# Gate logits of four units in one group of matmuls with the gate weights stationary

### Which function is being tuned?

```python
# x: (4608, 512), from attention
h = x @ w_in                              # (4608, 1024)
e = np.exp(h - h.max(-1, keepdims=True))
sm = e / (e.sum(-1, keepdims=True) + 1e-09)
solu = h * sm
mu = solu.mean(-1); var = ((solu - mu) ** 2).mean(-1)
x2 = ((solu - mu) / np.sqrt(var + 1e-06) * g_ln) @ w_out     # (4608, 512)
# mixture of experts, E = 8
logits = x2 @ w_gate                      # (4608, 8)
e_idx = argmax(logits)
gate_w = softmax(logits)[e_idx]
eom = sigmoid(x2 @ w_output_gate)         # (4608, 8)
out[t] = gate_w * eom[t, e_idx] * (relu(x2[t] @ w1[e]) @ w2[e])
```

### What was edited?

The logits of four units are made together, in the second step of a loop round. The gate weights, padded to 32 columns, are the stationary operand, and the transposed rows x2T of unit g the moving one. Unit g's result goes to partitions 32g to 32g+31 of one tile, LT. ScalarE copies it and one transpose gives the logits of four units with tokens on partitions. The per-unit logits and their copies are gone. The output rows are transposed into T1 in the following step, ahead of the transposes of the probabilities, and VectorE's copy of them goes ahead of its product with the exponentials. To free memory for four x2T, the exponentials are written in place into `cen`, and the square with its row sum is made in two halves, so that GpSimd has one addition more per unit.

```diff
-        x2T = sb("x2T", [P, KD, P], f32)
-        wg = sb("wg", [P, KD, 2 * NE], f32)
+        x2T0 = sb("x2T0", [P, DM], f32)
+        wg = sb("wg", [P, KD, GC], f32)                    # GC = 32
...
+        x2T = [x.rearrange("p (k t) -> p k t", k=KD) for x in (x2T0[:, :], xg1[:, :], spare[:, 0:DM], spare[:, DM:])]
+        lt = spare[:, 0:P]
+        squares = spare[:, DM:]
-        LG = L_ps[:, 0:2 * NE]
+        LT = L_ps[:, 256:256 + P]
+        LG = L_ps[:, 256 + P:]
... TensorE, step
+                later = has(-2) and not (isinstance(c, int) and c == 0)
+                if u == 2 and later:
+                    rank(c)
                 if has(-2):
-                    pe.wait_ge(x2T_ev, s - 1)
-                    at_least(pe, lg_ev, s - 2)
-                    if u == 3 and later:
-                        pe.wait_ge(rt_rec, c)
-                    for kk in range(KD):
-                        i = pe.matmul(LG, x2T[:, kk, :], wg[:, kk, :], start=(kk == 0), stop=(kk == KD - 1))
-                    i.then_inc(lg_done, 1)
+                    pe.wait_ge(x2_ev, s - 1)
+                    pe.wait_ge(dl1_ev, s if has(-1) else NT)
+                    at_least(pe, x2T_ev, s - 2)
+                    transposed(T1, [x2[u % 2][:, kk * P:(kk + 1) * P] for kk in range(KD)], ident[:, :]).then_inc(x2_tp, 1)
...
                         products(Y_ps, (dh, dl), DM, lambda part, c0: wts(1, part, 1, c0, HALF), kk, kk == 0, False)
+                if u == 1 and later:
+                    logits(c)
                 if has(2):
...
                 if has(0):
                     pe.wait_ge(cen_done, s + 1)
+                    if has(-2):
+                        pe.wait_ge(x2T_ev, s - 1)
                     transposed(T1, [cen[:, HALF + i * P:HALF + (i + 1) * P] for i in range(4)], ident[:, :]).then_inc(th1_tp, 1)
...
-                if has(-1):
-                    pe.wait_ge(x2_ev, s)
-                    transposed(T0, [x2[(u + 1) % 2][:, kk * P:(kk + 1) * P] for kk in range(KD)], ident[:, :]).then_inc(x2_tp, 1)
+                if u == 1 and later:
+                    pe.wait_ge(lt_ev, c)
+                    pe.transpose(LG, lt, ident[:, :]).then_inc(lg_tp, 1)
+
+            def logits(c):
+                pe.wait_ge(x2T_ev, c * UN)
+                at_least(pe, rt_rec, c - 1)
+                at_least(pe, lt_ev, c - 1)
+                for kk in range(KD):
+                    for g in range(UN):
+                        i = pe.matmul(LT[g * GC:(g + 1) * GC, :], wg[:, kk, :], x2T[g][:, kk, :], start=(kk == 0), stop=(kk == KD - 1))
+                i.then_inc(lt_done, 1)
             def rank(c):
-                pe.wait_ge(rt_oh, c)
+                pe.wait_ge(rt_ogs, c)
... ScalarE, step
-                    act.activation(eh[:, :], H_ps[:, :], ACT.Exp, bias=nmax_h[:, 0:1], accum_out=sum_e[:, 0:1]).then_inc(exp_h, 1)
+                    act.activation(cen[:, :], H_ps[:, :], ACT.Exp, bias=nmax_h[:, 0:1], accum_out=sum_e[:, 0:1]).then_inc(exp_h, 1)
...
-                    act.activation(eh[:, :], cen[:, :], ACT.Square, accum_out=sumsq[:, 0:1]).then_inc(sq_done, 1)
+                    if has(-2):
+                        at_least(act, lt_done, c if u >= 1 else c - 1)
+                    act.activation(squares, cen[:, 0:HALF], ACT.Square, accum_out=sumsq[:, 0:1]).then_inc(sq_half, 1)
+                    act.wait_ge(sq_half, s + 1)
+                    act.activation(squares, cen[:, HALF:], ACT.Square, accum_out=sumsq[:, 1:2]).then_inc(sq_done, 1)
+                if u == 1 and has(-2) and not (isinstance(c, int) and c == 0):
+                    act.wait_ge(lt_done, c)
+                    copy(lt, LT, lt_ev)
... VectorE, step
+                if has(-2):
+                    dve.wait_ge(x2_tp, s - 1)
+                    at_least(dve, lg_tp, c if u >= 2 else c - 1)
+                    dve.wait_ge(sq_done, s if has(-1) else NT)
+                    dve.tensor_copy(x2T[(u + 2) % 4], quad(T1)).then_inc(x2T_ev, 1)
                 if has(0):
                     dve.wait_ge(exp_h, s + 1)
-                    dve.scalar_tensor_tensor(cen[:, :], H_ps[:, :], 1.0, eh[:, :], ALU.mult, ALU.mult, accum_out=sum_t[:, 0:1]).then_inc(he_done, 1)
+                    dve.scalar_tensor_tensor(cen[:, :], H_ps[:, :], 1.0, cen[:, :], ALU.mult, ALU.mult, accum_out=sum_t[:, 0:1]).then_inc(he_done, 1)
...
-                if has(-2):
-                    dve.wait_ge(lg_done, s - 1)
-                    dve.tensor_copy(lg[:, (u + 2) % 4, :], LG).then_inc(lg_ev, 1)
...
-                if has(-1):
-                    dve.wait_ge(x2_tp, s)
-                    at_least(dve, lg_done, s - 1)
-                    dve.tensor_copy(x2T[:, :, :], quad(T0)).then_inc(x2T_ev, 1)
... VectorE, choices: reads LG in PSUM
-                dve.wait_ge(lg_ev, c * UN)
-                L, O = lg[:, :, 0:NE], lg[:, :, NE:]
+                dve.wait_ge(lg_tp, c)
+                both = LG.rearrange("p (u e) -> p u e", u=UN)
+                L, O = both[:, :, 0:NE], both[:, :, NE:2 * NE]
... GpSimd, per unit
-                pool.tensor_tensor(var[:, 0:1], sumsq[:, 0:1], rden[:, 0:1], ALU.mult).then_inc(rstd_chain, 1)
+                pool.tensor_tensor(var[:, 0:1], sumsq[:, 0:1], sumsq[:, 1:2], ALU.add).then_inc(rstd_chain, 1)
+                pool.tensor_tensor(var[:, 0:1], var[:, 0:1], rden[:, 0:1], ALU.mult).then_inc(rstd_chain, 1)
```

More of the change, by code:

```diff
@@ L26 @@
 PW = WC // PIECES
+GC = P // UN
 RING = 8
@@ L84, in build @@
         raw = stage[:, 4:6, :, :]
-        eh = blocks[:, 6, :]
+        spare = blocks[:, 6, :]
         prob = sb("prob", [P, H, CH], f32)
@@ L106, in build @@
         nmean = sb("nmean", [P, 1], f32)
-        sumsq = sb("sumsq", [P, 1], f32)
+        sumsq = sb("sumsq", [P, 2], f32)
         den = sb("den", [P, 1], f32)
@@ L118, in build @@
         srec = sb("srec", [P, H], f32)
-        lg = sb("lg", [P, UN, 2 * NE], f32)
         r_mx = sb("r_mx", [P, UN], f32)
@@ L207, in build @@
         xh_ev, xl_ev, mm1_done, hmax, exp_h, he_done = sems("xh_ev xl_ev mm1_done hmax exp_h he_done")
-        nmean_d, den_d, rden_d, cen_done, sq_done, rstd_chain, xs_done = sems("nmean_d den_d rden_d cen_done sq_done rstd_chain xs_done")
+        nmean_d, den_d, rden_d, cen_done, sq_half, sq_done, rstd_chain, xs_done = sems("nmean_d den_d rden_d cen_done sq_half sq_done rstd_chain xs_done")
         th0_tp, th1_tp, dh0_ev, dh1_ev, dl0_ev, dl1_ev = sems("th0_tp th1_tp dh0_ev dh1_ev dl0_ev dl1_ev")
-        mm2_done, x2_ev, x2_tp, x2T_ev, lg_done, lg_ev = sems("mm2_done x2_ev x2_tp x2T_ev lg_done lg_ev")
+        mm2_done, x2_ev, x2_tp, x2T_ev, lt_done, lt_ev, lg_tp = sems("mm2_done x2_ev x2_tp x2T_ev lt_done lt_ev lg_tp")
         rt_first, rt_d, rt_oh, rt_ogs, rt_ex, rt_eg = sems("rt_first rt_d rt_oh rt_ogs rt_ex rt_eg")
@@ L253, in slot_steps @@
             return last
-        staged = [x[:, :].rearrange("p (l n) -> p l n", l=2) for x in (eh, cen)] + [raw[:, b, :, :] for b in range(2)]
+        staged = [x[:, :].rearrange("p (l n) -> p l n", l=2) for x in (spare, cen)] + [raw[:, b, :, :] for b in range(2)]
         HIGH_PIECES = {(-2, "exp"): range(0, 2), (-1, "x"): range(2, 4), (0, "begin"): range(4, 6), (0, "x"): range(6, PIECES)}
@@ L447, in step @@
                     i.then_inc(mm1_done, 1)
+                later = has(-2) and not (isinstance(c, int) and c == 0)
+                if u == 2 and later:
+                    rank(c)
                 if has(-2):
-                    later = not (isinstance(c, int) and c == 0)
-                    if u == 2 and later:
-                        rank(c)
-                    pe.wait_ge(x2T_ev, s - 1)
-                    at_least(pe, lg_ev, s - 2)
-                    if u == 3 and later:
-                        pe.wait_ge(rt_rec, c)
-                    for kk in range(KD):
-                        i = pe.matmul(LG, x2T[:, kk, :], wg[:, kk, :], start=(kk == 0), stop=(kk == KD - 1))
-                    i.then_inc(lg_done, 1)
+                    pe.wait_ge(x2_ev, s - 1)
+                    pe.wait_ge(dl1_ev, s if has(-1) else NT)
+                    at_least(pe, x2T_ev, s - 2)
+                    transposed(T1, [x2[u % 2][:, kk * P:(kk + 1) * P] for kk in range(KD)], ident[:, :]).then_inc(x2_tp, 1)
                 if has(1):
                     pe.wait_ge(norm, s + 2)
-                    at_least(pe, x2T_ev, s - 1)
                     transposed(T0, [prob[:, 2 * r:2 * r + 2, :].rearrange("p a c -> p (a c)") for r in range(4)], ident[:, :]).then_inc(pt_tp, 1)
@@ L472, in step @@
                         products(Y_ps, (dh, dl), DM, lambda part, c0: wts(1, part, 1, c0, HALF), kk, kk == 0, False)
+                if u == 1 and later:
+                    logits(c)
                 if has(2):
                     pe.wait_ge(ld_qk[b], (c * 2 + u // 2 + 2) * 48)
-                    pe.wait_ge(zeroed, 3)
+                    pe.wait_ge(zeroed, 4)
                     at_least(pe, ssub, s + 2)
@@ L560, in _ @@
```

(28 more changed lines are left out.)

### What does the profiler show before the change?

How to read it: one execution, slowest core, us unless ns; L and a number is a source line. 1 busy time by engine, 2 the same in 40 slices (tenths; PEclk the granted TensorE clock), 3 DMA queues, 4 the chain that set the end, 5 groups by cost and what they waited for, 6 DMA issues and landing times.

```text
span 1145.5 us, 22549 instructions
## 1 busy us (share of the span) xinstructions
PE 1080.0 (94%) x6180; PEld 896.5 (78%) x6181; DVE 585.1 (51%) x1217; ACT 382.1 (33%) x644; POOL 216.4 (19%) x375
## 2 busy tenths in 40 slices
PE   4899999999999999999992999999999999999695
PEld 3688888888888888888882888888888888888584
DVE  6866767666675767666654333424333332332420
ACT  3433334333333334333330333324333332342321
POOL 2443211202120211202122011111111111111110
PEclk9899999999999999999996999999999999999898
DMA  7541232212221132212001444332423242142000
GB/s 225 183 139 59 62 74 73 63 47 74 73 62 62 60 73 73 64 46 74 29 19 47 120 131 128 126 119 80 124 92 125 77 136 84 54 137 75 28 30 28
DMA packets 57270, 96.70 MB, mean 84 GB/s; under 512 B 15759, under 2 KB 15887, under 8 KB 57233
## 3 DMA queue, kind: packets, MB, share of 16 engines
q1 hardware_dynamic: 47168, 75.60, 21.7%
q0 software_dynamic: 7968, 20.61, 6.1%
q10 hardware_dynamic: 2096, 0.04, 0.1%
HBM read 76.66 MB, written 20.60 MB: 85 GB/s over the span
## 4 chain that ended last, share of the span: by engine, by line
PE 91%; DVE 2%; DMA 2%; issue 1%; ACT 1%; SPq 0%; POOL 0%; ACTq 0%; DVEq 0%; POOLq 0%
PE Y_ps L431 37%; PE H_ps L431 36%; PE T L423 6%; PE S_ps L480 3%; PE X_ps L490 3%; PE L_ps L458 3%; PE X_ps L423 2%; PE S_ps L423 2%; DMA stage<-in_k 1%; ACT x L623 1%; DVE wx L684 1%; DMA stage<-in_moe_w_out 0%; DMA prob<-x_rows,slot_rec 0%; DVE dl L684 0%; POOL route_table L1010 0%
## 5 line engine op out<-in xcount | busy, mean ns | idle before, releaser
L431 PE MATMUL Y_ps<-wx,dh 128*128 (+1 forms) x1216 | 386.3, 399 | 2.7 <-DVE dl L684 2.6
L431 PE MATMUL H_ps<-wx,xh 128*128 (+1 forms) x1216 | 336.5, 399 | 12.2 <-DVE wx L684 8.7
L431 PEld LDWEIGHTS H_ps<-wx,xh 128*128 128x128 f32 x1216 | 225.0, 190 | 57.6 <-issue 11.8
L431 PEld LDWEIGHTS Y_ps<-wx,dh 128*128 128x128 f32 x1216 | 220.1, 188 | 49.5 <-issue 8.1
L431 PE MATMUL Y_ps<-wx,dl 128*128 (+1 forms) x608 | 238.2, 392 | 0.0
L431 PE MATMUL H_ps<-wx,xl 128*128 (+1 forms) x608 | 188.7, 392 | 0.0
L684 DVE TENSOR_TENSOR wx<-stage,wx (+1 forms) x63 | 76.6, 1225 | 156.9 <-ACT wx L637 156.3
L431 PEld LDWEIGHTS H_ps<-wx,xl 128*128 128x128 f32 x608 | 115.0, 189 | 25.1
L431 PEld LDWEIGHTS Y_ps<-wx,dl 128*128 128x128 f32 x608 | 114.1, 188 | 25.4
L564 ACT ACTIVATE stage<-T 64x512 f32<-64x512 f32 x36 | 21.3, 592 | 206.7 <-PE T L423 167.4
L716 DVE TENSOR_REDUCE nmax_h<-H_ps 128x1 f32<-128x1024 f32 x36 | 44.1, 1224 | 86.1 <-PE H_ps L431 86.1
(11 more groups left out here) (161 smaller groups left out, 1252.7 us busy)
## 6 DMA issues: line engine op xcount, KB each, us to landing
stage<-in_moe_w SPq DMA_DIRECT2D x128, 256.0 KB, 3.0
stage<-in_q SPq DMA_DIRECT2D x36, 256.0 KB, 2.9
stage<-in_k SPq DMA_DIRECT2D x72, 128.0 KB, 3.1
stage<-in_v SPq DMA_DIRECT2D x36, 256.0 KB, 3.2
x_rows<-x SPq DMA_DIRECT2D x36, 256.0 KB, 2.0
stage<-in_moe_w_out SPq DMA_DIRECT2D x4, 512.0 KB, 3.9
stage<-in_moe_w_in SPq DMA_DIRECT2D x3, 512.0 KB, 8.5
slot_rec<-route_table SPq DMA_DIRECT2D x40, 2.0 KB, 1.6
```

The lines of the kernel that those rows point to most:

```text
L431: i = pe.matmul(acc[:, c0:c0 + HALF], x[:, kk, :], w(part, kk * cols + c0), start=first and x is hi and part == 0, stop=last and x is lo)
```

### What were the times without the change?

| | |
|---|---|
| median of 3 executions | 1148.81 us (1148.08 to 6159.94) |
| the profiled execution's own time | 1147.24 us |
| its span in the profile | 1145.5 us |
| granted TensorE clock, mean | 0.979 |
| busy: TensorE matmul / weight load | 1080.0 us (94%) / 896.5 us (78%) |
| busy: VectorE / ScalarE / GpSimd | 585.1 us (51%) / 382.1 us (33%) / 216.4 us (19%) |
| share of the chain that ended last, TensorE | 91% |
| of it, L_ps at line 458 (logits) | 3% |

### Faster or slower?

New time over old: 0.9736, so faster.

The changed kernel takes 1117.85 us (median of four executions, 1117.23 to 1118.34). Its ratio to the kernel before is 0.9736, interval 0.9721 to 0.9750. Run again later beside the last experiments it took 1117.62 us, ratio 0.9724 (0.9708 to 0.9740). It is 2.7% faster. The forecast was 1129 us in a range from 1120 to 1140: the direction was right, the gain is 31 us where 19 us were forecast, and the time lies outside the range.

A forecast was written before the change was run, and what follows sets the result against it. TensorE was taken to bound the first stage's 36 steps. From 1148.8 us, minus 37 (1.02 a step), plus 17 for nine gate groups, plus 1 for the drain, gave 1130; it predicted 1129 us, between 1120 and 1140.

The forecast's parts named there:

- The grouped logits: First stage, TensorE, once in four steps: 32 added passes 1.6 us, with transpose and shape changes 1.85, nine times, 17 us.
- the case of full overlap: Grouped gate matmuls: four column groups overlap twice as well as the scores' two, 32 passes 0.95 us, kernel 1124 us.
- The logits of one unit: First stage, every step: eight matmuls moving only 16 columns hold TensorE 0.80 us, which is removed.
- The wait for ScalarE's eviction: End of each step: output transposes stand 0.28 us behind ScalarE's scaled eviction; made later, 0.22 us of it is saved.
- The drain: After the first stage: two more passes through ScalarE and TensorE before the choices, 1 us longer.
- The claim that VectorE and ScalarE have slack: First stage: VectorE idles 3.77 us before its row maximum, so moved copy and second half-square go unseen by TensorE.
- The way to a slower kernel: Grouped gate matmuls: no overlap of small column groups, 0.16 us a pass, 32 passes 5.1 us, kernel about 1161 us.

The follow-up runs named there:

- the last experiments: The changed kernel with ranking operands (triangle, ones, one-hot choices) in bf16, 1114.48 us; the same with the grouped gate matmuls behind the attention output, 1114.06 us.

### Why the forecast had the right sign and too small a gain

The changed kernel is faster because TensorE, which works 94% of the time, has 3.5 us less to do or wait for in every four steps: a round went from 64.35 to 60.82 us. The main cause is the grouping: alone it took 2.4 us off a round and 18 us off the kernel, because the 32 passes of four units (an fp32 product is two passes) run in four column groups side by side and hold TensorE for 1.01 us. The forecast was 4 x 1.02 - 1.85 = 2.2 us a round: 1.35 for the grouping, measured 2.31 to 2.36, and 0.88 for moving the output transposes, measured 1.17 to 1.22. It got the place and the direction of each term right, and missed the size of all three in the same direction.

- **The grouped logits, forecast 1.6 us and 1.85 with the last transpose and the turns, measured 1.01 and 1.24.** This is the step that failed most, 0.6 us a round or about 5 us of the 11 that are missing. The forecast took the rate of the attention scores, 0.058 us a pass, and then a value between it and full overlap. But the scores alternate two column groups, and their 0.058 is half of 0.11, the time from one pass to the next in one group. With four groups the set takes eight passes of one group, 8 x 0.11 = 0.9 us. The forecast had this number as the case of full overlap and did not believe it. Making the 16 matmuls twice added 0.87 us to the step; making them group by group added 1.32 us to it and 11 us to the kernel, in pairs 0.45 us and 4 us.
- **The logits of one unit, forecast 0.80 us a step, measured 0.84 to 0.91.** At their own place they cost 0.84 to 0.88 us (the kernel before against the one with grouped logits and the transposes at the old place); with logits by unit, put between two other products, and everything else as in the changed kernel a step takes 15.71 instead of 14.80 us. The 0.80 was the time from the first matmul of the logits to the first of the next kind. It leaves out what the turn between two kinds of matmul costs the neighbour: the transposes behind the logits held TensorE for 0.39 us, and for 0.35 behind other transposes. That is 0.2 to 0.4 us a round, 2 to 4 us in all.
- **The wait for ScalarE's eviction, forecast 0.22 us a step, measured 0.28 and about 0.35 in an ordinary step.** The profile showed 0.28 us of idle weight loading, and the forecast cut it since loads run ahead of matmuls. Nothing of it was hidden: with the transposes put back at the end of the step the stretch from the last transposes of the centred rows to the next H is 1.08 us, and in the changed kernel the same work takes 0.80 in its two places. Over a round the move is worth 1.17 us, 0.3 more than forecast, 2.5 us in all.
- **The drain, forecast 1 us longer, measured unchanged** (20.5 and 20.4 us from the last row maximum to the last ranking). One copy and one transpose were added and the copies of single logits went; what each is worth there was not measured.
- **The claim that VectorE and ScalarE have slack** was read from VectorE's idle 3.8 us ahead of its row maximum in one step. In the other steps of a round that idle time was 3.60, 2.17 and 0.79 us, and it does not say when the copy is needed: the gate group waits for the copy, not the row maximum. The claim holds for the square and for the copy in three steps of four. In the step with the gate group there is none: the copy ends at 348.50 us and the group starts at 348.75. With a second copy and a second square in every step, TensorE waited for the copy and each such step was 0.74 us longer, 6 us in the 35 steps and 7 to 10 us in all with the drain; with the gate group one place later the steps were as short as without it. It did not change the outcome, but the change was closer to a loss there than forecast.
- **The way to a slower kernel** that was named, no overlap between column groups and 0.16 us a pass, 1161 us in all, did not happen. The 0.16 was a misreading as well: it is the 0.64 us from the first start to the last end of four transposes, divided by four, but sets of four start 0.44 us apart, 0.11 a pass. At 0.11 without overlap the same sum gives about 1147 us, not a slower kernel (an estimate). With all four products of a group in a row TensorE still took the next group's matmuls ahead, and the kernel took 1128.7 us.

The two halves add: the grouping alone gave 1130.4 us (18 us), the move of the transposes alone 1137.4 us (11 us), both 1117.9 us (31 us). The range was too narrow above all because two sizes that were rounded toward caution (1.6 us where full overlap gave 0.95, and 0.22 of 0.28 us) and one that was read too small were added as if their errors would cancel.

### What carries over to other kernels?

Where many products share a small stationary matrix of at most 32 columns, put them into four column groups and alternate the groups in the innermost loop; count the longest group alone, passes times the time from one pass to the next in one group. On an engine that is busy all the time, a wait of 0.3 us once a step is worth as much as work of that length, and the way out is to do the work one step later, at a place where its operand is ready and its target free in every step of the round: in the middle of H the same transposes waited for their target in one step of four, in another the gate group came ahead of its copy, and the kernel lost 21 us. Before adding work to an engine "with slack", find each instruction that another engine waits for, in every step of the round, and not only the longest idle time.

### What did the runs show of the hardware?

- At a granted clock of 1.00, passes of fp32 matmuls with 128 moving columns start 0.11 us apart in one column group, 0.058 on average with two groups of 64 and 0.032 with four of 32 (1.01 us / 32). The Trainium skill (TensorEngine Tiling (Array Packing), Theoretical Speedup) states up to 4 times for 32 columns; 0.11 / 0.032 is 3.4 times, the turns at both ends included.
- Even when the program lists the matmuls group by group, TensorE starts the next column group while three passes of the one before are still to come (354.19 us; they start at 354.29, 354.40 and 354.51). So a bad order costs 2.37 us here and not 3.5.
- A ranking pair in bf16, one pass each, holds TensorE for 0.06 us where two fp32 passes each hold it for 0.36 us, with the same 128 columns of weights.
- With 1.5 us more work in the chain at the end of the stage, one profiled execution took 4.5 us longer: the granted clock was 0.50 (1.2 GHz) for 3.4 us at the last Y, after TensorE had stood for 2.19 us, and again ahead of the last gate group, whose matmuls took 0.42 us instead of 0.27. Two of its five executions were of this kind (1122 to 1123 us), three were not (1118 to 1120 us). The longer chain alone does not settle it: another execution with the same additions kept 1.00 through the last Y.
